# Attention, a rational feed-forward and experts on one core: steps of the attention in new places, its first unit in halves, its last unit's end woven in by a table

### Which function is being tuned?

```python
# attention: batch 4, heads 8, sequence 768, head size 48
mag = np.sqrt(a_re * a_re + a_im * a_im)
scale = np.minimum(mag, 0.999) / (mag + 1e-06)
a_re_n, a_im_n = (a_re * scale, a_im * scale)
for t in range(S):
    ar, ai = (a_re_n[:, :, t, :, None], a_im_n[:, :, t, :, None])
    new_re = ar * S_re - ai * S_im
    new_im = ar * S_im + ai * S_re
    kv = np.einsum('bhd,bhe->bhde', k[:, :, t], v[:, :, t])
    S_re, S_im = (new_re + kv, new_im)
    y[:, :, t] = np.einsum('bhd,bhde->bhe', q[:, :, t], S_re)
# feed-forward: 3072 tokens, 384 -> 2048 -> 384
h = x @ w_in
P = a[0] + a[1] * h + a[2] * h**2 + a[3] * h**3
Q = 1.0 + np.abs(b[0]) * np.abs(h) + np.abs(b[1]) * h**2
x = (P / (Q + 1e-06)) @ w_out
# experts: 8 of 384 -> 1024 -> 384; P: balanced softmax of x @ w_gate
for e in range(E):
    out += P[:, e:e + 1] * (np.maximum(x @ w1[e], 0.0) @ w2[e])
```

### What was edited?

The tables of places have new values. For the first unit alone the normalizing is done in two halves of the columns, the clearing of tiles comes after the sum of squares, and the scan over segments is on VectorE in place of GpSimd. The scaling at size 64, on GpSimd for all units but the last, is on VectorE for all. The load of q and k of unit u+1 waits for that unit's decay, and no longer for the turning of k in unit u; the load of the decay inputs of u+2 goes with it. The end of the last unit is put into the feed-forward by `LAST_END_AT`, a table that gives each engine a step and one of four places in it, in place of `END_STEPS`, which gave all engines the same steps.

```diff
--- before.py
+++ after.py
 RING = 4
-PREPARE_AT = {"PE": (-3, -1, 2, 3, 3, 3, 3, 4, 4, 5, 5, 5, 5, 5, 5, 6, 6, 6, 6, 6, 7, 7, 8, 10, 10, 10, 10, 10, 10, 10, 10),
-              "DVE": (-3, -2, 0, 2, 3, 3, 3, 4, 4, 5, 5, 5, 5, 5, 5, 5, 5, 5, 5, 5, 6, 7, 8, 8, 8, 8, 8, 8, 8, 8, 8),
-              "ACT": (-4, -3, -1, 1, 2, 2, 2, 3, 3, 6, 6, 6, 6, 6, 6, 6, 6, 6, 6, 6, 6, 7, 8, 9, 9, 9, 10, 10, 10, 10, 10)}
-END_AT = {"PE": (3, 3, 5, 6, 6, 7, 9, 10),
-          "DVE": (4, 4, 5, 6, 7, 7, 9, 10),
-          "ACT": (2, 4, 5, 6, 7, 7, 9, 9)}
-SPLIT_AT = (1, 3, 6, 8)
-END_STEPS = {-1: 1, 0: 1, 1: 1, 2: 3, 3: 2}
+PREPARE_AT = {"PE": (-3, -1, 3, 3, 3, 3, 3, 3, 4, 4, 4, 5, 5, 5, 5, 5, 5, 5, 6, 6, 6, 7, 8, 9, 10, 10, 10, 10, 10, 10, 11),
+              "DVE": (-3, -2, 1, 1, 3, 3, 3, 3, 3, 3, 3, 3, 3, 3, 3, 3, 4, 5, 5, 5, 5, 6, 8, 8, 8, 8, 8, 8, 8, 9, 10),
+              "ACT": (-4, -3, -1, 0, 3, 3, 3, 3, 3, 3, 3, 3, 4, 4, 5, 6, 6, 6, 6, 6, 6, 6, 8, 9, 9, 9, 9, 9, 10, 10, 10)}
+END_AT = {"PE": (2, 3, 5, 7, 7, 7, 10, 10),
+          "DVE": (2, 2, 6, 6, 7, 7, 10, 11),
+          "ACT": (2, 3, 5, 8, 8, 8, 10, 10)}
+SPLIT_AT = (0, 2, 5, 6)
+LAST_END_AT = {"PE": ((0, 0), (0, 0), (0, 0), (0, 0), (1, 0), (1, 0), (1, 1), (2, 1)),
+               "DVE": ((-1, 1), (-1, 1), (-1, 1), (0, 1), (1, 2), (2, 0), (2, 3), (3, 1)),
+               "ACT": ((-1, 1), (-1, 1), (-1, 1), (1, 0), (2, 0), (2, 0), (3, 0), (3, 1))}
...
     ac.add_instruction(mybir.InstLoadActFuncSet(name=nc.get_next_instruction_name(), act_func_set_id=LN_EXP_SET))
-    for eng in (pe, ve, po):
+    for eng in (pe, po):
         eng.wait_ge(L_const.sem, L_const.at("consts"))
-    ve.tensor_scalar(small[:, 0:4], small[:, 0:4], -1.0, None, ALU.mult).then_inc(V.sem, V.tick("factors"))
...
+        def parts_of(u):
+
+            n = 2 if u == 0 else 1
+            return [(i, slice(i * NAT // n, (i + 1) * NAT // n)) for i in range(n)]
+
+        def decay_of(c):
+            return M2[:, c.start // HD:c.stop // HD, :, :]
+
+        def scanned(u):
+
+            return G if u else V
...
             def tail(u):
                 kt, qt = KT[u % 2], QT[u % 2]
-                if u + 1 < NU:
-                    pe.wait_ge(G.sem, G.at("scaled", u, 1, 7))
-                else:
-                    pe.wait_ge(V.sem, V.at("scaled", u, 1, 7))
+                pe.wait_ge(V.sem, V.at("scaled", u, 1, 7))
...
+            def clear():
+                ve.wait_ge(L_const.sem, L_const.at("consts"))
+                ve.tensor_scalar(small[:, 0:4], small[:, 0:4], -1.0, None, ALU.mult).then_inc(V.sem, V.tick("factors"))
+                for bk in bank[5:7]:
+                    ve.memset(bk[:, :], 0.0).then_inc(V.sem, V.tick())
+                ve.memset(PG[:, 0, :, :], 1.0).then_inc(V.sem, V.tick())
+                ve.memset(EX[:, 0, :, :], 1.0).then_inc(V.sem, V.tick())
+                ve.memset(PG[:, 1, :, :], 0.0).then_inc(V.sem, V.tick())
+                ve.memset(EX[:, 1, :, :], 0.0).then_inc(V.sem, V.tick("cleared"))
+
             def natural(u):
                 C = rotation(u)
                 re, im = C[:, 0, :], C[:, 1, :]
                 Cg = C[:, :, :].rearrange("p c (g j d) -> p c g j d", g=NGRP, d=HD)
                 yield
-                ve.wait_ge(A.sem, A.at("squares", u))
-                stt(w0, w0, LARGE, w1, ALU.min, ALU.add, "square_sum", u)
-                yield
-                yield
-                ve.wait_ge(A.sem, A.at("root_square", u))
-                tt(w3, w0, w3, ALU.mult, "near_one", u)
-                yield
-                yield
-                ve.wait_ge(A.sem, A.at("correction", u))
-                tt(w2, w2, w3, ALU.mult, "inverse_magnitude", u)
+                for i, c in parts_of(u):
+                    ve.wait_ge(A.sem, A.at("squares", u, i))
+                    stt(w0[:, c], w0[:, c], LARGE, w1[:, c], ALU.min, ALU.add, "square_sum", u, i)
+                if u == 0:
+                    clear()
+                yield
+                yield
+                for i, c in parts_of(u):
+                    ve.wait_ge(A.sem, A.at("root_square", u, i))
+                    tt(w3[:, c], w0[:, c], w3[:, c], ALU.mult, "near_one", u, i)
...
+                if u == 0:
+                    ve.wait_ge(A.sem, A.at("segments_out", u))
+                    for dist in DIST:
+                        cmul(X0[:, :, :, dist:], X0[:, :, :, 0:NSEG - dist], both(X0[:, 0, :, dist:]), both(X0[:, 1, :, dist:]),
+                             tk1[:, :, :, dist:], tk2[:, :, :, dist:])
+                    copy(EX[:, :, :, 1:].rearrange("p c h s -> p (c h) s"),
+                         X0[:, :, :, 0:NSEG - 1].rearrange("p c h s -> p (c h) s"), "before_segment", u)
...
                     li = 6 + (size == 64)
-                    if size == 32 or u == NU - 1:
-                        ve.wait_ge(T.sem, T.at("blocks", u, runs[-1][0]))
-                        ve.wait_ge(V.sem, V.at("scaled", u, half, li - 1))
-                        update(u, half, size, li)
+                    ve.wait_ge(T.sem, T.at("blocks", u, runs[-1][0]))
+                    ve.wait_ge(V.sem, V.at("scaled", u, half, li - 1))
+                    update(u, half, size, li)
...
-            for bk in bank[5:7]:
-                ve.memset(bk[:, :], 0.0).then_inc(V.sem, V.tick())
-            ve.memset(PG[:, 0, :, :], 1.0).then_inc(V.sem, V.tick())
-            ve.memset(EX[:, 0, :, :], 1.0).then_inc(V.sem, V.tick())
-            ve.memset(PG[:, 1, :, :], 0.0).then_inc(V.sem, V.tick())
-            ve.memset(EX[:, 1, :, :], 0.0).then_inc(V.sem, V.tick("cleared"))
-            settle()
...
-                act(w0, rotation(u)[:, 0, :], ACT.Square, bias=nudge)
-                act(w1, rotation(u)[:, 1, :], ACT.Square, "squares", u)
...
+                for i, c in parts_of(u):
+                    act(w0[:, c], rotation(u)[:, 0, c], ACT.Square, bias=nudge)
+                    act(w1[:, c], rotation(u)[:, 1, c], ACT.Square, "squares", u, i)
+                yield
+                yield
+                for i, c in parts_of(u):
+                    ac.wait_ge(V.sem, V.at("square_sum", u, i))
+                    act(w2[:, c], w0[:, c], ACT.Ln)
+                    settle()
+                    act(w2[:, c], w2[:, c], ACT.Exp, scale=-0.5)
+                    settle()
+                    act(w3[:, c], w2[:, c], ACT.Square, "root_square", u, i)
+                yield
+                yield
...
-            def scan(u):
+            for u in range(1, NU):
+                totals(u - 1)
...
-            def chunk_scaling(u):
-                for size, half, runs in large_blocks():
-                    if size == 64:
-                        po.wait_ge(T.sem, T.at("blocks", u, runs[-1][0]))
-                        po.wait_ge(V.sem, V.at("scaled", u, half, 6))
-                        kq, tl = to_scale(u, half, size)
-                        tt(kq, kq, tl, ALU.mult, "scaled", u, half, 7)
-
-            scan(0)
-            for u in range(NU):
-                totals(u)
-                if u + 1 < NU:
-                    scan(u + 1)
-                    chunk_scaling(u)
+            totals(NU - 1)
...
             load_a(1)
-            sp.wait_ge(V.sem, V.at("k_turned", 0, 1))
-            load_a(2)
-            load_qk(1)
             for u in range(NU):
                 if u == NU - 1:
                     for j in range(2):
                         sp.wait_ge(V.sem, V.at("split", j))
                         load_piece(j + 2)
+                else:
+                    sp.wait_ge(V.sem, V.at("decay", u + 1, 0))
+                    load_qk(u + 1)
+                if u + 2 < NU:
+                    load_a(u + 2)
                 if u:
                     sp.wait_ge(V.sem, V.at("y_low", u - 1, 3))
                     move_y(u - 1)
@@ -901,13 +915,8 @@
                 if u == 4:
                     load_x(0)
                     sp.dma_start(Wg[:, :, :], io["moe2_w_gate"].rearrange("(k p) e -> p k e", p=P)).then_inc(L_wg.sem, L_wg.tick("w_gate"))
-                if u + 1 < NU:
+                if u + 2 == NU:
                     sp.wait_ge(V.sem, V.at("k_turned", u + 1, 1))
-                if u + 3 < NU:
-                    load_a(u + 3)
-                if u + 2 < NU:
-                    load_qk(u + 2)
-                elif u + 2 == NU:
                     load_piece(0)
                     load_piece(1)
...
-        def some_of(end, s):
-
-            for _ in range(END_STEPS.get(s, 0)):
+        def some_of(end, eng, s, place):
+
+            for _ in range(LAST_END_AT[eng].count((s, place))):
...
-                if s >= 2:
-                    some_of(tensor_end, s)
+                some_of(tensor_end, "PE", s, 0)
                 if f < NF:
...
-                if s < 2:
-                    some_of(tensor_end, s)
+                some_of(tensor_end, "PE", s, 1)
...
+                some_of(vector_end, "DVE", s, 0)
                 f = s
...
-                some_of(vector_end, s)
```

(82 more changed lines are left out.)

### What did one profiled run look like?

The page is one execution under the profiler, slowest core; times in us unless marked ns, Lnnn a source line. Parts: engine busy times, 40 slices in busy tenths (PEclk is TensorE's granted clock), DMA queues, the critical chain, the costliest instruction groups (busy, mean ns, idle before and its releaser), DMA issues.

```text
span 2769.9 us, 50060 instructions
## 1 busy us (share of the span) xinstructions
PE 2436.5 (88%) x22031; PEld 2158.7 (78%) x22031; DVE 1533.8 (55%) x2238; ACT 924.2 (33%) x1493; POOL 476.7 (17%) x429
## 2 busy tenths in 40 slices
PE   2366666666799999999999999999999999999999
PEld 1355555555678888689999999998999999999898
DVE  5788788888698888662344333333333333333332
ACT  3244333443498999721111111112111111111211
POOL 2333423243056666400000000000000000000000
PEclk8666766577799999999999999999999999999999
DMA  2012201211250000100000000000000000000001
GB/s 74 24 37 62 62 21 43 85 46 45 56 177 1 1 1 1 46 24 1 24 23 16 8 24 23 1 24 23 1 23 24 1 23 23 23 1 24 1 12 57
DMA packets 62280, 82.03 MB, mean 30 GB/s; under 512 B 27504, under 2 KB 44144, under 8 KB 62064
## 3 DMA queue, kind: packets, MB, share of 16 engines
q1 hardware_dynamic: 62064, 78.83, 8.8%
HBM read 64.67 MB, written 14.16 MB: 28 GB/s over the span
## 4 chain that ended last, share of the span: by engine, by line
PE 76%; DVE 13%; issue 4%; POOL 4%; ACT 2%; DMA 0%; SPq 0%; DVEq 0%; ACTq 0%; POOLq 0%
PE bank L955 24%; PE bank L957 23%; PE bank L956 23%; DVE W L490 5%; POOL W L818 2%; DVE KQ L490 2%; PE bank L413 1%; POOL X L818 1%; PE bank L426 1%; DVE QK L490 1%; DVE a_odd L490 1%; DVE entry L490 1%; PE bank L364 1%; PE bank L442 1%; DVE states L490 1%
## 5 line engine op out<-in xcount | busy, mean ns | idle before, releaser
L1326 ACT ACTIVATE Hh<-bank 128x512 fp32r<-128x512 f32 x384 | 229.7, 598 | 1307.8 <-PE bank L957 1307.8
L1274 DVE SCALAR_TENSOR_TENSOR Hl<-bank,Hh 128x512 fp32r<-128x512 f32 x384 | 265.5, 692 | 519.8 <-ACT Hh L1326 519.4
L955 PE MATMUL bank<-W2h,Hh 128*128 128x384 f32 x1536 | 514.3, 335 | 0.0
L957 PE MATMUL bank<-W2h,Hl 128*128 128x384 f32 x1536 | 514.1, 335 | 0.0
L956 PE MATMUL bank<-W2l,Hh 128*128 128x384 f32 x1536 | 513.6, 334 | 0.0
L1290 DVE SCALAR_TENSOR_TENSOR acc<-bank,Pw,acc 128x384 f32<-128x384 f32 x336 | 207.6, 618 | 412.8 <-PE bank L957 411.9
L957 PE MATMUL bank<-x_rest,W1l 128*128 128x512 f32 x960 | 374.8, 390 | 0.0
L956 PE MATMUL bank<-x_rest,W1h 128*128 128x512 f32 x960 | 374.6, 390 | 0.0
L955 PE MATMUL bank<-x_rest,W1h 128*128 128x512 f32 x960 | 373.8, 389 | 0.0
L955 PEld LDWEIGHTS bank<-W2h,Hh 128*128 128x128 f32 x1536 | 288.4, 188 | 3.1
L956 PEld LDWEIGHTS bank<-W2l,Hh 128*128 128x128 f32 x1536 | 288.3, 188 | 3.1
(11 more groups left out here) (171 smaller groups left out, 3713.2 us busy)
## 6 DMA issues: line engine op xcount, KB each, us to landing
entry<-in_moe_w SPq DMA_DIRECT2D x32, 768.0 KB, 5.6
x_rest<-x_store SPq DMA_DIRECT2D x10, 768.0 KB, 12.3
entry<-in_q SPq DMA_DIRECT2D x8, 576.0 KB, 6.6
K<-in_k SPq DMA_DIRECT2D x8, 576.0 KB, 7.8
Vs<-in_v SPq DMA_DIRECT2D x8, 576.0 KB, 6.4
x_store<-yh SPq DMA_DIRECT2D x16, 288.0 KB, 3.5
x_store<-yl SPq DMA_DIRECT2D x16, 288.0 KB, 4.6
out<-acc SPq DMA_DIRECT2D x6, 768.0 KB, 3.5
```

Source lines behind the costliest of these rows:

```text
L955: pe.matmul(out, ah, bh, start=first, stop=False)
L957: return pe.matmul(out, al, bh, start=False, stop=last)
L1274: ve.scalar_tensor_tensor(out=Hl[hb][:, f, :], in0=bank[f][:, :], scalar=0.0, in1=Hh[hb][:, f, :].bitcast(F32), op0=ALU.max, op1=ALU.subtr ...
L1326: ac.activation(Hh[hb][:, f, :], bank[f][:, :], ACT.Relu).then_inc(A.sem, A.tick("hidden_high", u, n, f))
```

### How fast was the old version?

| what | us |
|---|---|
| time, median of 3 | 2763.32 (2762.49 to 2766.8) |
| the profiled execution: its own time | 2771.15 |
| the profiled execution: span | 2769.9 |
| TensorE matmuls busy | 2436.5 (88%) |
| VectorE busy | 1533.8 (55%) |
| ScalarE busy | 924.2 (33%) |
| GpSimd busy | 476.7 (17%) |

### Faster or slower?

The kernel now needs 1.7% less time.

The changed kernel takes 2720.35 us (median of 4, 2718.42 to 2726.2) against 2765.06 us (median of 4, 2762.49 to 2768.99) for the kernel before beside it: 44.7 us less, a ratio of 0.9832 with a 95% interval of 0.9815 to 0.9848. The forecast was 2734 us, with a range of 2710 to 2764.

The account below looks back on a forecast made before the run. Attention, up to about 728 us, was taken as bound by VectorE and a chain hopping between engines, the expert stage as untouched; 10 + 14 + 5 = 29 us, 2763 to 2734 us, range 2710 to 2764.

Parts of the forecast that it names:

- The first unit, 10 us: Start of attention, where nothing else overlaps: later clearing, normalizing in halves and a faster scan save 10 us together.
- Clearing later and working in halves: Normalizing at the kernel's start, until shortly before 27.89 us: clears moved later and half tiles should save 5 us or so.
- the estimate of 1.1 us a step: Five-step scan on VectorE at the start: 1.1 us a step in all for 248 columns and fewer, some 5 us less.
- two per unit add about 3.7 us to VectorE: Attention units: two scalings, 1.85 us each on VectorE, add about 3.7 us there and take 6 us off GpSimd's queue.
- The strongest way to the other side, 2774 us: Attention: scalings on the longest engine, VectorE, and denser preparation cost 3 us more in each of seven units; slower 0.10.
- The places in the bodies, 14 us: Seven attention units: earlier group products and scan win back VectorE idle time, about 2 us net each; least certain term.
- The last unit's end, 5 us: From 728 to 770 us, TensorE busy 29.8 of 42 us: weaving by engine returns 5 us.
- weaving by engine can return part of those 12 us: From 728 to 770 us: giving each engine its own places returns part of TensorE's 12 us idle, taken as 5 us.

### Why was the prediction right, and where it was not?

The forecast of 2734 us for 2763 was right in direction and its range held the measured 2720.35 us, but the gain was 44.7 us where 29 us were summed: 10 for the first unit, 14 for new places in the bodies of the units, 5 for the last unit's end. That the range held the time is in part luck, since the sum left one part out and took another at a third of its size. Four parts of the change made the gain, no one of them alone. Undone one at a time in the changed kernel, they cost: the table that gives the last unit's end its places among the feed-forward, 14.4 us (2734.44 us without it); the loads moved from the turning of k to the making of the decay, 14.7 us (2734.33 us); the new places in the bodies of the units, 12.4 us (2733.87 us). The fourth, the first unit, is read from the two traces: its first block product starts 10.4 us earlier. The first three are differences of ratios to the kernel before, times 2765 us, and each is known to some 6 us. The four add to 52 us, 7 us over the measured gain; that lies within what they are known to, and they share a little (with the loads put back the first block product starts 1 us later).

**The first unit, 10 us: right, and for the stated reasons.** Nothing overlaps it. Clearing later and working in halves brought the second complex product from 27.89 to 23.04 us (5 us forecast, 4.9 us measured), and the scan on VectorE took 6.0 us in place of 10.5 us (5 us forecast, 4.4 us measured; the estimate of 1.1 us a step fits five steps in 6.0 us). The old form of the first unit was not tried by itself; these are rows of the two traces.

**The scaling at size 64 on VectorE: no clear cost, no clear gain.** The step "two per unit add about 3.7 us to VectorE" was right for the operations (14 of 1.76 us in seven units) but not for the engine: against the changed kernel with the scaling put back on GpSimd, VectorE was busy only 11.5 us more and not 24.6 us, since operations beside GpSimd's scaling took up to 3.0 us there for 0.96 us. That run took 2721.98 us, which the intervals don't part from the whole change. The strongest way to the other side, 2774 us, leaned on this cost and on scalings held back by denser places; the seven periods got 24.4 us shorter instead.

**The places in the bodies, 14 us: about right, 12.4 us.** It is what the tables alone return (2733.87 us without them), known to some 6 us. The reason holds: the group products now run on VectorE without foreign work among them (15.6 to 11.9 us a unit), though the scan gives back 3 us, as its operations on GpSimd then run beside scalings on VectorE. But that the seven periods fell by 24.4 us and not by 14 has another cause, the next one.

**The loads: the cause that the prediction left out.** It had no term for them, and took VectorE and the chain between engines for all that bounds the attention. TensorE also waits for its instructions there: 59.5 us in all before, mostly near the starts of bodies, where blocks of many short products follow one another. Each of these waits ends 1.2 to 1.6 us behind a packet of the instruction queue, and beside other transfers that packet starts later: 2.3 us (median) in place of 0.9 us behind the moment when TensorE began the 256 instructions before. In the kernel before, four loads of 576 KB were issued at about that moment. With the loads at the decay's making these waits sum to 35.3 us; with the loads put back to 45.1 us, and the seven periods (from one unit's product of pair totals to the next) grow from 581.2 to 591.1 us; with copies there that nothing waits for, to 51.4 us, and six periods grow by 11.5 us. The moved loads alone make the kernel before some 8 us faster (2758.15 for 2766.2 us). That the loads arrive at another time, or in another order, is ruled out as the main cause, since the copies leave both as they were in those six periods. In the first body the chain shows packet by packet: with the loads put back the instruction packet ran from 63.92 to 64.95 us and the wait was 4.13 us, for 60.77 to 62.14 us and 2.35 us with the loads moved. The new places of the weight splits were not tried by themselves.

The Trainium skill, in "Runtime: NRT & Kernel Launch", section "Instruction fetch mechanics", says that fetching a kernel's instructions is hidden by the pace at which they are issued. The trace differs here: TensorE waited for issue 2.35 us where the DMA engines carried nothing but instructions, 4.13 us beside loads, and each such wait ends shortly behind an instruction packet.

**The last unit's end, 5 us: mis-sized, 14.4 us.** The step that went wrong is "weaving by engine can return part of those 12 us": it took TensorE's idle time of 12 us, from 728 to 770 us, for a ceiling, and put the term at 5 us. But TensorE was not what set that stretch. The second product of the feed-forward may start only when the last unit's output is split, and that split stood on VectorE behind polynomial steps and weight splits of the feed-forward, so that the product started 30.7 us behind the first absolute value; with the table it is 16.5 us. With the old table alone put back it is 30.6 us, and the kernel takes 2734.44 us. The whole pipeline of 96 steps shifts by these 14.2 us, and the stretch from first to last absolute value fell by 14.3 us. What should have been read is the wait that opens the steady pipeline, not the idle time of one engine in a window.

### What carries over to other kernels?

Look at what the DMA engines carry while an engine runs many short instructions: if its waits are put down to issue, move the big loads to a stretch where that engine runs little, even if they then come later, as long as they are still in time. Where one stage runs into the next, find the event that lets the next reach its steady pace and count how far it can move; that is the gain, whatever the idle times say. In a stretch without overlap, a sum of durations forecasts well; in a woven one, undo parts one by one, since several small causes add up.

### What did the runs show of the hardware?

Traffic that shares nothing with TensorE's operands still held it back: four device-memory copies of 576 KB per unit, to a tensor that nothing reads, made TensorE's waits for issue 51.4 us in place of 35.3 us. All 214 such waits in eight traces end 1.2 to 1.6 us behind a packet of 16,384 bytes on the instruction queue, at one place in a count of TensorE's instructions by 256, and the packet starts 2.3 us (median) in place of 0.9 us behind the start of the 256 instructions before it where other transfers run. And work moved from GpSimd to VectorE cost VectorE less than half of its own length, 11.5 us for 24.6 us, since GpSimd had slowed VectorE while it did that work.
